# Delta-rule attention and two mixture layers on one core: base inverses stepped on even and odd rows in turns

**Profiler page.** The page is one execution under the profiler, slowest core; times in us unless marked ns, Lnnn a source line. Parts: engine busy times, 40 slices in busy tenths (PEclk is TensorE's granted clock), DMA queues, the critical chain, the costliest instruction groups (busy, mean ns, idle before and its releaser), DMA issues.

```text
span 1093.2 us, 28306 instructions
## 1 busy us (share of the span) xinstructions
PE 1029.5 (94%) x11853; PEld 957.4 (88%) x11853; DVE 720.0 (66%) x1429; ACT 478.2 (44%) x705; POOL 155.5 (14%) x140
## 2 busy tenths in 40 slices
PE   4688998999999999999999889999999999999995
PEld 4676897889889888889889889999999999999994
DVE  5987675567567567622457676776768676776774
ACT  2611424414512622512345354656546564654653
POOL 0000000010020011012204212212111211112111
PEclk8599999999999999999999989999999999999998
DMA  9140130141142033012454873516233623625221
GB/s 366 49 153 19 55 97 28 62 130 47 41 129 69 3 100 99 3 62 95 175 186 137 256 225 53 167 23 174 44 102 96 165 52 96 215 44 163 41 43 22
DMA packets 49674, 111.63 MB, mean 102 GB/s; under 512 B 3888, under 2 KB 36144, under 8 KB 47664
## 3 DMA queue, kind: packets, MB, share of 16 engines
q1 hardware_dynamic: 37504, 87.94, 24.3%
q0 software_dynamic: 10992, 20.70, 9.7%
q10 hardware_dynamic: 1088, 1.65, 0.4%
HBM read 146.83 MB, written 29.51 MB: 161 GB/s over the span
## 4 chain that ended last, share of the span: by engine, by line
PE 81%; DVE 7%; ACT 4%; DMA 3%; issue 3%; SPq 1%; POOLq 0%; DVEq 0%; ACTq 0%
PE ps L1547 37%; PE ps L1703 18%; PE ps L1595 7%; PE ps L1489 2%; PE ps L1398 2%; PE ps L1513 2%; PE ps L1427 2%; PE ps L1508 2%; PE ps L1499 2%; PE ps L1410 2%; DMA w1s<-in_we 1%; PE ps L1608 1%; DVE prod L937 1%; DVE x L940 1%; DMA rows<-padrow 1%
## 5 line engine op out<-in xcount | busy, mean ns | idle before, releaser
L1547 PE MATMUL ps<-xr,wr_in 128*128 128x512 f32 x972 | 241.2, 402 | 3.9 <-DVE xr L982 2.1
L1703 PE MATMUL ps<-w2r,hbT 128*128 128x384 f32 x1320 | 237.4, 337 | 1.2 <-DVE hbT L1199 1.2
L1703 PEld LDWEIGHTS ps<-w2r,hbT 128*128 128x128 f32 x1320 | 227.7, 188 | 3.1 <-DVE hbT L1199 1.7
L1547 PEld LDWEIGHTS ps<-xr,wr_in 128*128 128x128 f32 x972 | 181.8, 191 | 44.5 <-ACT h L701 2.6
L1547 PE MATMUL ps<-xbT,w1r 128*128 128x256 f32 x1728 | 213.6, 285 | 3.9 <-DVE xbT L1028 3.9
L1547 PEld LDWEIGHTS ps<-xbT,w1r 128*128 128x128 f32 x1728 | 212.5, 194 | 4.3 <-DVE w1r L1028 4.3
L595 POOL DMA_INDIRECT out_rows<-yb,idx x55 | 90.9, 1653 | 393.4 <-DVE yb L1217 305.7
L1028 DVE TENSOR_TENSOR w1r<-w1s,w1r 128x768 fp32r<-128x768 f32 x128 | 121.2, 957 | 30.6 <-ACT w1r L739 28.4
L755 ACT ACTIVATE hbT<-ps 128x512 fp32r<-128x512 f32 x96 | 57.2, 597 | 164.0 <-PE ps L1547 161.4
L739 ACT CAST w1r<-w1s 128x768 fp32r<-128x768 f32 x128 | 104.4, 827 | 36.1 <-DMA w1s<-in_we 36.1
L1028 DVE TENSOR_TENSOR w2r<-w2s,w2r 128x768 fp32r<-128x768 f32 x128 | 113.8, 951 | 1.9 <-ACT w2r L743 1.9
(11 more groups left out here) (205 smaller groups left out, 1114.2 us busy)
## 6 DMA issues: line engine op xcount, KB each, us to landing
w1s<-in_we SPq DMA_DIRECT2D x32, 1536.0 KB
w2s<-in_we SPq DMA_DIRECT2D x32, 1536.0 KB
kq_s<-in_kq SPq DMA_DIRECT2D x12, 1024.0 KB, 4.8
xb<-rows SPq DMA_DIRECT2D x25, 402.0 KB
kv_s<-in_kv SPq DMA_DIRECT2D x24, 384.0 KB, 3.6
k_early<-in_kq SPq DMA_DIRECT2D x12, 512.0 KB, 3.9
out_rows<-padrow SPq DMA_DIRECT2D x13, 384.0 KB, 4.0
w_in<-in_w_blocks SPq DMA_DIRECT2D x3, 1152.0 KB, 13.6
```

The source lines that it names most:

```text
L1547: mm = pe.matmul(dst, w, m, start=(n == 0), stop=(n == len(todo) - 1))
L1703: mm = pe.matmul(ps[:, 6 + h, 0:MD], hbT[:, a, f, h * P:h * P + P], w2r[par][:, b, f], start=(f == 0 and n == 0), stop=(f == FT2 - 1 and n ...
```

**Timings so far.**

- time, median of 3 runs: 1087.82 us (1087.2 to 1089.55)
- the profiled execution: 1095.08 us, span 1093.2 us
- PE, TensorE's matmuls, busy: 1029.5 us (94%)
- DVE busy: 720.0 us (66%), 1429 instructions
- ACT busy: 478.2 us (44%)
- base inverse, products (L937): 186 instructions, 63.2 us busy, mean 340 ns
- base inverse, subtractions (L940): 186 instructions, 63.8 us busy, mean 343 ns

**Task.**

```python
for t in range(S):                                  # S = 768
    kt, vt, bt = k_n[:, :, t], v[:, :, t], beta[:, :, t, None]
    y[:, :, t] = einsum('bhd,bhde->bhe', q[:, :, t], state)
    v_old = einsum('bhde,bhd->bhe', state, kt)
    state = state + bt[..., None] * einsum('bhd,bhe->bhde', kt, vt - v_old)
x = y as 3072 rows of 384
x = maximum(maximum(x @ w1, x @ w2), x @ w3) @ w_out            # 384 -> 768 -> 384
logits = x @ w_gate + log1p(exp(x @ w_noise)) * noise           # 8 experts
# the two best experts of each token, softmax of their two logits as weights
out[token] += weight * (maximum(x @ w1[e], 0) @ w2[e])          # 384 -> 1024 -> 384
```

**Change tried.** Each step k but the first is done on the even and then on the odd rows of `x`: four operations in place of two, with a buffer of products for either parity, and each operation waits for the step's earlier operation on its own rows. The operations are issued in the order product even, product odd, subtraction even, subtraction odd. The number of steps stays 31. The table `base_done` is changed for the inverse of index 2: it begins one slot earlier in the first token tile and all its 31 steps are placed in that tile, where 28 were.

```diff
--- before.py
+++ after.py
@@ -100,7 +100,7 @@
         off = sba("off", [P, BLK, Q])
         ag = sba("ag", [P, Q, Q])
         x = sba("x", [P, Q, Q])
-        prod = sba("prod", [P, Q * Q // 4])
+        prod = sba("prod", [P, 2, Q * Q // 8 + 8])
         root = sba("root", [P, Q])
         nrm = sba("nrm", [P, Q])
         rn = sba("rn", [P, Q])
@@ -312,7 +312,11 @@
             return D_BANKS if isinstance(j, int) and j == 0 else 0
 
         N_CONST = 2
-        STEPS = 2 * (Q - 1)
+        def base_ops(k):
+
+            return 2 * k + 2 * max(k - 1, 0)
+
+        STEPS = base_ops(Q - 1)
 
         H_BANKS, C_BANKS, E_BANKS, D_BANKS = 0, 2, 4, 6
 
@@ -362,8 +366,8 @@
 
         def base_done(n, t, i):
 
-            low, first = place(n - 1, "low"), place(n - 2, "gram1") + 4
-            early = FIRST_BASE if n == 1 else 28
+            low, first = place(n - 1, "low"), place(n - 2, "gram1") + (3 if n == 2 else 4)
+            early = {1: FIRST_BASE, 2: Q - 1}.get(n, 28)
             if t == n - 1:
                 return early + (Q - 1 - early) * min(i + 1, low) // low
             return 0 if i < first else early * (i - first + 1) // (SLOT - first)
@@ -926,18 +930,26 @@
             def base(cp, lo, hi):
 
                 for k in range(lo, hi):
-                    done = STEPS * cp + 2 * k
-                    j, n = k + 1, Q - 1 - k
-                    part = prod[:, 0:j * n].rearrange("p (j i) -> p j i", j=j)
-                    if k == 0:
-                        dve.wait_ge(s_ag, cp + 1)
-                        dve.wait_ge(s_x0, cp + 1)
-                    else:
-                        dve.wait_ge(s_base, done)
-                    nc.vector.tensor_tensor(part, x[:, 0:j, k].unsqueeze(2).to_broadcast([P, j, n]),
-                                            bc(ag[:, k, j:Q], j), ALU.mult).then_inc(s_base, 1)
-                    dve.wait_ge(s_base, done + 1)
-                    nc.vector.tensor_tensor(x[:, 0:j, j:Q], x[:, 0:j, j:Q], part, ALU.subtract).then_inc(s_base, 1)
+                    now = STEPS * cp + base_ops(k)
+                    groups = 2 if k else 1
+                    n = Q - 1 - k
+                    rows = [slice(g, k + 1, 2) for g in range(groups)]
+                    many = [(k + 2 - g) // 2 for g in range(groups)]
+                    part = [prod[:, g, 0:many[g] * n].rearrange("p (j i) -> p j i", i=n) for g in range(groups)]
+                    for g in range(groups):
+                        if k == 0:
+                            dve.wait_ge(s_ag, cp + 1)
+                            dve.wait_ge(s_x0, cp + 1)
+                        elif k == 1:
+                            dve.wait_ge(s_base, now)
+                        else:
+                            dve.wait_ge(s_base, now - 1 + g)
+                        nc.vector.tensor_tensor(part[g], x[:, rows[g], k].unsqueeze(2).to_broadcast([P, many[g], n]),
+                                                bc(ag[:, k, k + 1:Q], many[g]), ALU.mult).then_inc(s_base, 1)
+                    for g in range(groups):
+                        dve.wait_ge(s_base, now + 1 + g)
+                        nc.vector.tensor_tensor(x[:, rows[g], k + 1:Q], x[:, rows[g], k + 1:Q], part[g], ALU.subtract
+                                                ).then_inc(s_base, 1)
 
             def columns_of(cp):
```

**Outcome.** New time over old: 0.9966, so close to no change.

| | before | after |
|---|---|---|
| median beside each other | 1089.44 us | 1085.60 us |
| ratio after / before, 95% interval | | 0.9966 [0.9953, 0.9980] |
| the profiled execution | 1095.08 us, span 1093.2 | 1085.84 us, span 1083.9 |
| DVE instructions, busy | 1429, 720.0 us | 1789, 717.6 us |

The change makes the kernel faster by 3.7 us (1,089.44 x 0.0034; the ratio is that of the measurement and not of the two medians), with an interval of 2.2 to 5.1 us. The forecast was a gain of 4.7 us, to 1083.1 us, range 1079.5 to 1086.0.

The account below looks back on a forecast made before the run. TensorE, busy 94% of the span, was taken as the bound, so shorter DVE operations pay only where it waits. Gains of 2.7 + 0.9 + 1.1 = 4.7 us gave 1083.1 us, range 1079.5 to 1086.0.

Parts of the forecast that it names:

- the first inverse: First pair's base inverse, wholly on the path: TensorE waits 7.9 us for its transpose; 2.7 us come off.
- The price of a step: DVE step at 256 elements: four half operations at 0.07 us beside the elements take 0.82 us instead of 0.91.
- The second inverse: Its last eleven steps, in the first tile ahead of a TensorE wait of up to 1.7 us: gain 0.9 us.
- The third inverse: Its last three steps leave the second tile for slots where TensorE is expected full: gain about 1.1 us.
- the clock: TensorE's granted clock, 0.5 in the second slice, may move with the shorter pause: a microsecond or two either way.
- The later inverses: Base inverses after the third, hidden behind full tiles: next to nothing gained.
- The rival that did not come: Each of 180 added DVE operations costs 0.18 us; first inverse grows about 10 us, time about 1099 us; slower 0.05.

**Why the prediction was right about the first inverse and too high in the sum.**

- **The cause.** The forecast was that the first pair's base inverse, for which TensorE has to wait, would lose 2.7 us, since an operation that does not need the last one's result starts after 0.07 us beside its elements and not after 0.18. This held. The inverse went from 23.36 to 20.40 us, 2.96 us less, in each of four traces that had it. With even and odd rows in turns in this one inverse and nothing else changed the kernel took 1084.72 us beside 1088.68 us (ratio 0.9967, 0.9946 to 0.9987), as much as the full change gained (0.9966, 0.9953 to 0.9980). With the same half operations in an order in which each needs the last one's result, the inverse took 35.0 us and the kernel 1131.63 us. The gain is the overlap of independent operations in the one inverse that TensorE waits for.
- **The price of a step.** Forecast 0.82 us for the step of 256 elements, down from 0.91; measured 0.81 us, down from 0.92. A 128-element operation lasts 0.29 us, and its independent successor starts after 0.20 us: 0.135 us for the elements and 0.07 us besides. The Trainium skill, on its page "Vector Engine (DVE) Microarchitecture Reference", section 5.2, puts the cost per instruction after queue overlap at about 75 ns; this trace agrees. The page "VectorE: DVE Perf Modes" of the Trainium skill says in the section "The DRAIN you can't avoid" that the next operation does not start until the pipe is empty, but adds that an operation that is not held starts earlier. Taken alone, the first statement does not hold here; what the page adds does, as starts 0.20 us apart of operations that last 0.29 us show.
- **The second inverse: the step that failed.** The forecast counted 0.9 us for its last eleven steps, which run in the first token tile ahead of a wait of TensorE of 1.7 us. That wait shrank by 0.1 us. What was missed is that DVE does not do these steps in one go. They lie in slots, between maxima that wait for TensorE's products. In the chain of waits before, DVE was released by a product of TensorE at 98.58 us, and from there to the transpose at 104.40 us only the last five steps remain, among about 3.2 us of other operations:

```profile
98.58 0.69 DVE h L1003
...
101.40 1.49 DVE wr_in L991 x3
102.89 0.60 DVE h L998
...
104.40 1.92 DVE ag L946
```

  After the change DVE stands 0.20 us idle before the same maximum, and from it to the transpose 5.73 us pass instead of 5.82 (the chain of waits after):

```profile
96.34 0.69 DVE h L1015
...
102.07 1.92 DVE ag L958
```

  The larger of the eleven steps were shortened ahead of a point at which DVE waits for TensorE, where it gains nothing, and the five that count are the smallest of the inverse. Term: 0.9 us forecast, 0.09 us measured.
- **The third inverse: the place was right, and most of its worth was lost.** Forecast 1.1 us for moving its last three steps out of the second tile; it took 1.28 us for them, from 41.02 to 42.30 us in the first inverse. That stretch begins with the subtraction of the first of the three steps; with its product, which starts at 40.74 us, they take 1.56 us. And only two of the three had stood behind the tile's first maximum, the point from which the path runs. The timeline of DVE before:

```profile
178.59 0.69 DVE L998 TENSOR_TENSOR h<-ps,h 128x512 f32<-128x512 f32 x1 [3.74 <-ACT h L701]
...
180.19 1.94 DVE L946 STREAM_TRANSPOSE ag<-x 128x1024 f32<-128x1024 f32 x1
```

  and after:

```profile
176.30 0.69 DVE L1010 TENSOR_TENSOR h<-ps,h 128x512 f32<-128x512 f32 x1 [5.05 <-ACT h L705]
176.91 2.02 DVE L958 STREAM_TRANSPOSE ag<-x 128x1024 f32<-128x1024 f32 x1
```

  The transpose follows the maximum after 0.61 us instead of 1.60 us. From this maximum to the next pair's Gram products the kernel was 0.96 us shorter at equal clock (17.05 us with even and odd rows in turns and the old step table, 16.09 us with the new step table and the old stepping). Two things took this back. The forecast expected the moved steps to land where TensorE is full, at no cost; with turns in both, the first tile's last slots were 0.39 us longer with the new table (11.89 us) than with the old one (11.50 us). And in both traces of the full change TensorE's granted clock was 0.5 of full for 6.8 us in one piece at that place. The corner products took 3.62 and 2.73 us instead of 2.21, and the stretch 18.76 and 18.92 us, no less than the 18.41 us before, where the clock was down for as long but in two pieces. The forecast named the clock as a microsecond or two either way but put it at the first inverse's pause. There 1.2 GHz held until some 14 us after TensorE's restart, before the change and in its first trace, and until 12.4 us after it in the second.
- **The later inverses.** Forecast next to nothing. Turns in all six inverses, with the old step table, gave 1084.67 us, turns in the first alone 1084.72 us. This agrees, though a difference of one or two microseconds would not show in these times.
- **The sum.** At equal clock the terms that can be read are 2.96 us for the first inverse, 0.09 for the second and 0.96 for the third, less what the new table costs in the first tile. In that place the full change is 0.05 us shorter than the kernel before (11.89 against 11.94 us), so the sum is about 4.1 us. Between these places the first trace of the change loses some 0.3 us, for which it shows no reason. With the drop as the two traces of the change have it, the third term turns into a loss of 0.35 to 0.5 us against the kernel before, and the sum is about 2.6 to 2.8 us. Read in one piece, from the first product of the first inverse to the transpose of the fourth pair's blocks, the two traces of the change are 2.5 and 2.0 us shorter than that of before. Measured were 3.7 us (2.2 to 5.1), and 1.4 us (-0.7 to 3.5) in a second measurement. Weighted by their intervals the two give about 2.9 us, an estimate. The predicted 4.7 us lies inside the first interval and outside the second; the direction held, and so did the range (1085.60 us, with 1086.0 as its upper end), and the size was too high by the second inverse and by the clock. That the first measurement came within 1 us of the forecast is in part luck.
- **The rival that did not come.** Had each added operation cost the old 0.18 us, the time would have been about 1099 us. That price is real, 0.19 us, where operations are chained; it was 0.07 us in turns. The forecast spoke of 180 added operations. There are 360 (1789 instead of 1429), 60 of them in the first inverse; its 10 us and 1099 us, reckoned from 0.36 us a step, go by the right number.

**What to carry to other kernels.**

A chain of short DVE operations, each waiting for the last, pays about 0.19 us per operation beside its elements; two independent halves in turns pay 0.07 us, and a step of four such operations was shorter than the two that it replaced, by 0.11 us at 256 elements and 0.06 us at 60. It paid where another engine waits for the end of the chain: the same turns in the other five inverses, most of whose steps lie behind full TensorE tiles, moved the time by nothing that could be measured (2.4 us of gain, 0.4 to 4.4, beside 3.6 us, 1.4 to 5.9). Before a gain is summed from steps ahead of a wait, look for the last point at which that engine was itself released by another, since only what lies behind it counts.

**What the runs showed of the hardware.**

- Four executions had 6.8 us at half the clock within the same work and lost different amounts: two pieces of 3.4 us cost 1.4 us over 17.05 us (two executions, kernels with the old table), one piece of 6.8 us cost 2.7 to 2.8 us over 16.09 us (two executions, the full change). The first of the two pieces was over before the corner products began. TensorE was busy through it (4.00 of the 4 us from 184 us on, before the change), but the chain of waits ran over DVE and ScalarE. The second piece alone accounts for the loss: the product group behind the corner took 3.84 and 3.85 us instead of 2.29. So the same time at 1.2 GHz cost twice as much where all of it fell on products that the next engine waited for.
- Kernels whose base inverses are stepped alike in this stretch took 303.45 us (the kernel before), 297.71 and 297.74 us for the same work at the full clock. Short pauses between small products, of 0.3 to 0.4 us, that the profile puts down to no wait make 2.4 us of this, and longer busy time the rest. A difference of two spans should be cut into stretches before it is laid to a change.
